# Small constants, the first expert's choice and one weight split in an attention and mixture-of-experts kernel

### What does this kernel compute?

```python
def _attn_ref(r, k, v, w, u):                       # B, H, S, D = 4, 8, 768, 48
    for t in range(S):
        cur = np.einsum('bhd,bhe->bhde', u[None] * kt, vt)
        y[:, :, t] = np.einsum('bhd,bhde->bhe', rt, state + cur)
        state = w[None, :, :, None] * state + np.einsum('bhd,bhe->bhde', kt, vt)

def _moe_ref(x, modality_id, w_gate, modality_bias, w1, w2):   # 3072 tokens, 384 wide, 8 experts, 1024 hidden
    logits = x @ w_gate + modality_bias[modality_id]
    e_idx = np.argmax(logits, axis=1)
    gate_w = softmax(logits)[np.arange(N), e_idx]
    for e in range(E):
        out[mask] = gate_w[mask, None] * (np.maximum(x[mask] @ w1[e], 0.0) @ w2[e])

def _moe2_ref(x, w1, w2, w3, w_out):                # 384 -> 768 -> 384
    h = np.maximum(np.maximum(x @ w1, x @ w2), x @ w3)
    return h @ w_out
```

### What does the change do?

The loads of u, the gate's weights, the bias and the modality move behind the loads of tile 0 (u) and tile 1 (the others), and two of them are laid out contiguously. The token bias is made by VectorE in tile 1 with a predicated copy, and GpSimd makes `fold` and the routing constants later. ScalarE writes the zeros into PSUM, and the decay is turned after the first scores. The count for the first expert is made one tile earlier in another PSUM bank, copied out by VectorE, and TensorE waits for the choice only after the attention. In the slots, ScalarE splits w1 ahead of relu. Cut to its core:

```diff
@@ constants of the attention stage
-START_AT = CB - 1
+START_AT = CB - 2
...
@@ sync (loads)
-            sp.dma_start(u_sb, u.partition_broadcast(P)).then_inc(const_in, 16)
-            sp.wait_ge(wcol_set, 2)
-            for n in range(2):
-                sp.dma_start(wg_sb[DP * n:DP * n + D], w_gate.rearrange("(a n d) e -> n d a e", n=2, d=D)[n]).then_inc(const_in, 16)
-            sp.dma_start(bias_sb, bias.partition_broadcast(P)).then_inc(const_in, 16)
-            sp.dma_start(mod_sb, modality.rearrange("(t p) w -> p t w", p=P)).then_inc(const_in, 16)
+            def load_consts():
+                sp.wait_ge(wcol_set, 2)
+                for n in range(2):
+                    sp.dma_start(wg_sb[DP * n:DP * n + D].rearrange("p a e -> p (a e)"), w_gate[n]).then_inc(wg_in, 16)
+                sp.dma_start(bias_sb, bias.partition_broadcast(P)).then_inc(const_in, 16)
+                sp.dma_start(mod_sb.rearrange("p t w -> p (t w)"), modality).then_inc(const_in, 16)
...
+                if isinstance(i, int) and i == 0:
+                    sp.dma_start(u_sb, u.partition_broadcast(P)).then_inc(u_in, 16)
+                if isinstance(i, int) and i == 1:
+                    load_consts()
@@ gpsimd
-            link(pool.tensor_copy(fold, ident[:, 0:E]))
-            for a in range(1, NPAIR):
-                link(pool.tensor_tensor(fold, fold, ident[:, PART * a:PART * a + E], ALU.add))
             for c in range(1, RING // 2):
                 pool.memset(rkT[:, 2 * c:2 * c + 2], 0.0).then_inc(zeros_set[c], 1)
-            pool.tensor_copy(later_b, later[:, 0, :])
...
-            pool.iota(rank_of, pattern=[[-1, E]], base=E, channel_multiplier=0, allow_small_or_imprecise_dtypes=True)
-            pool.wait_ge(const_in, 80)
-            link(pool.tensor_copy(mod_f, mod_sb[:, :, 0]))
-            for m in range(2):
-                link(pool.tensor_scalar(mod_is[:, m, :], mod_f, float(m), None, ALU.is_equal))
-            for m, dst in enumerate((tok_bias, tok_bias1)):
-                link(pool.tensor_tensor(dst, mod_is[:, m, :].unsqueeze(2).to_broadcast([P, NT, E]),
-                                        bias_sb[:, m, :].unsqueeze(1).to_broadcast([P, NT, E]), ALU.mult))
-            link(pool.tensor_tensor(tok_bias, tok_bias, tok_bias1, ALU.add))
-            pool.engine_nop().then_inc(pool_const, 1)
...
+            def fold_ones():
+                link(pool.tensor_copy(fold, ident[:, 0:E]))
+                for a in range(1, NPAIR):
+                    link(pool.tensor_tensor(fold, fold, ident[:, PART * a:PART * a + E], ALU.add))
+                pool.engine_nop().then_inc(pool_const, 1)
+            def routing_consts():
+                pool.tensor_copy(later_b, later[:, 0, :])
...
+                pool.iota(rank_of, pattern=[[-1, E]], base=E, channel_multiplier=0, allow_small_or_imprecise_dtypes=True)
+                pool.engine_nop().then_inc(pool_const, 1)
...
             bonus_products(0, 2, 2)
+            fold_ones()
...
+                if static and i == 1:
+                    routing_consts()
@@ scalar
-            act.wait_ge(decay_tr, 1)
-            turned_decay = ps[:, PS, :].rearrange("p (q o n s) -> p q o n s", q=2, o=2, n=2)[:, :, :, :, 0:D]
...
+            act.wait_ge(pool_const, 1)
+            flat = later[:, :, :].rearrange("p h t -> p (h t)")
             for n in range(2):
+                act.activation(ps[:, PYT + n, :], flat, ACT.Copy, scale=0.0)
+            act.activation(ps[:, PP, 0:P], ident[:, :], ACT.Copy, scale=0.0)
+            act.activation(ps[:, PKV, :], flat, ACT.Copy, scale=0.0).then_inc(ps_zeroed, 1)
...
-            act.wait_ge(pool_const, 1)
             bonus_diagonal(0, 0)
+            act.wait_ge(decay_tr, 1)
+            turned_decay = ps[:, PYK, :].rearrange("p (q o n s) -> p q o n s", q=2, o=2, n=2)[:, :, :, :, 0:D]
...
             bonus_diagonal(1, 1)
...
+                split_w1(j + 1)
                 relu(j + 1)
-                split_w1(j + 1)
@@ vector
-            dve.memset(ps[:, PYT:PYT + 2, :], 0.0)
-            dve.memset(ps[:, PP, 0:P], 0.0)
-            dve.memset(ps[:, PKV, :], 0.0).then_inc(ps_zeroed, 1)
...
-            dve.tensor_tensor(gk, gT[:, 1], wpow[:, 7, :].unsqueeze(2).to_broadcast([P, NPAIR, P]),
-                              ALU.mult).then_inc(decay_T, 1)
...
+                if isinstance(i, int) and i == START_AT - 2:
+                    link(dve.tensor_copy(count0, ps[:, PL, HALF:HALF + E]))
                 dve.tensor_tensor(logits[:, bass.ds(i, 1), :].rearrange("p a e -> p (a e)"), ps[:, PL, 0:E],
                                   tok_bias[:, bass.ds(i, 1), :].rearrange("p a e -> p (a e)"), ALU.add).then_inc(lg_ready, 1)
...
             scale_rkT(0, 0, 0)
+            dve.tensor_tensor(gk, gT[:, 1], wpow[:, 7, :].unsqueeze(2).to_broadcast([P, NPAIR, P]),
+                              ALU.mult).then_inc(decay_T, 1)
...
-                if static and i == 2:
-                    dve.wait_ge(pool_const, 2)
+                if static and i == 1:
+                    bias_of_tokens()
...
-                if static and i == START_AT:
+                if static and i == START_AT + 1:
                     start_expert()
                 if static and i == START_AT - 1:
                     start_onehot()
+            def bias_of_tokens():
+                dve.wait_ge(const_in, 32)
+                link(dve.tensor_copy(tok_bias, bias_sb[:, 0, :].unsqueeze(1).to_broadcast([P, NT, E])))
+                dve.copy_predicated(tok_bias, mod_sb[:, :, 0].unsqueeze(2).to_broadcast([P, NT, E]),
+                                    bias_sb[:, 1, :].unsqueeze(1).to_broadcast([P, NT, E])).then_inc(bias_ready, 1)
+                dve.wait_ge(bias_ready, 1)
             def start_onehot():
+                dve.wait_ge(pool_const, 3)
...
             def start_expert():
-                dve.wait_ge(count0_done, 1)
-                link(dve.tensor_reduce(mx0[:, 0:1], ps[:, PKV, 0:E], AX_X, ALU.max))
+                link(dve.tensor_reduce(mx0[:, 0:1], count0, AX_X, ALU.max))
@@ tensor
-            pe.wait_ge(pool_const, 1)
-            pe.wait_ge(decay_T, 1)
-            for a in range(NPAIR):
-                last = pe.transpose(ps[:, PS, a * P:(a + 1) * P], gk[:, a, :], ident[:, :])
-            last.then_inc(decay_tr, 1)
-            pe.wait_ge(decay_ready, 1)
-            pe.wait_ge(ps_zeroed, 1)
+            def turn_decay():
+                pe.wait_ge(decay_T, 1)
+                for a in range(NPAIR):
+                    last = pe.transpose(ps[:, PYK, a * P:(a + 1) * P], gk[:, a, :], ident[:, :])
+                last.then_inc(decay_tr, 1)
...
-            def start_count():
-                pe.wait_ge(onehot0_ready, 1)
-                pe.wait_ge(z_ready, CB - 1)
-                pe.matmul(ps[:, PKV, 0:E], ones_b, onehot0, start=True, stop=True).then_inc(count0_done, 1)
...
+                if isinstance(i, int) and i == START_AT - 2:
+                    pe.wait_ge(onehot0_ready, 1)
+                    pe.matmul(ps[:, PL, HALF:HALF + E], ones_b, onehot0, start=True, stop=True)
                 pe.matmul(ps[:, PL, 0:E], lpart[0:PROWS, c % 2, :], fold[0:PROWS, :], start=True, stop=True).then_inc(l_done, 1)
...
+            pe.wait_ge(pool_const, 1)
             scores(0, 0)
+            turn_decay()
+            pe.wait_ge(ps_zeroed, 1)
...
+                if static and i == 1:
+                    pe.wait_ge(wg_in, 32)
...
-                if static and i == START_AT:
-                    start_count()
-                    pe.wait_ge(start_ready, 1)
...
+            pe.wait_ge(start_ready, 1)
             start = pe.value_load(start_i[0:1, 0:1], min_val=0, max_val=E - 1)
@@ kernel (layout of two small inputs)
-        "modality": inputs["moe_modality_id"].view(np.int32).reshape(N, 2),
-        "w_gate": inputs["moe_w_gate"],
+        "modality": inputs["moe_modality_id"].view(np.int32).reshape(NT, P, 2).transpose(1, 0, 2).reshape(P, 2 * NT),
+        "w_gate": inputs["moe_w_gate"].reshape(NPAIR, 2, D, E).transpose(1, 2, 0, 3).reshape(2, D, NPAIR * E),
```

More of the change, by code:

```diff
@@ L143, in attention_moe_kernel @@
         mod_sb = take("mod_sb", [P, NT, 2], I32)
-        mod_f = take("mod_f", [P, NT])
-        mod_is = take("mod_is", [P, 2, NT])
         tok_bias = take("tok_bias", [P, NT, E])
-        tok_bias1 = take("tok_bias1", [P, NT, E])
         logits = take("logits", [P, NT, E])
@@ L150, in attention_moe_kernel @@
         eq0 = take("eq0", [P, 2, E])
+        count0 = take("count0", [P, E])
         onehot0 = take("onehot0", [P, E], BF16)
@@ L227, in attention_moe_kernel @@
         const_in = sem("const_in")
+        u_in = sem("u_in")
+        wg_in = sem("wg_in")
         w_in = sem("w_in")
@@ L233, in attention_moe_kernel @@
         pool_const = sem("pool_const")
+        bias_ready = sem("bias_ready")
         chain = sem("chain")
@@ L263, in attention_moe_kernel @@
         onehot0_ready = sem("onehot0_ready")
```

(53 more changed lines are left out.)

### What did one profiled run look like?

How to read it: one execution, slowest core, us unless ns; L and a number is a source line. 1 busy time by engine, 2 the same in 40 slices (tenths; PEclk the granted TensorE clock), 3 DMA queues, 4 the chain that set the end, 5 groups by cost and what they waited for, 6 DMA issues and landing times.

```text
span 749.4 us, 14947 instructions
## 1 busy us (share of the span) xinstructions
PE 672.5 (90%) x4653; PEld 586.4 (78%) x4654; DVE 291.1 (39%) x545; ACT 253.7 (34%) x552; POOL 226.2 (30%) x256
## 2 busy tenths in 40 slices
PE   1879997038999999899999769999999999999998
PEld 1768886027999999799999648898888988988987
DVE  7989996965222223522222112203212122032020
ACT  2756774224233334433322133213123132131211
POOL 8976781622111111111111063303113033032120
PEclk9989999559999999999999969999999999999999
DMA  7979993236122222622211030010001001100101
GB/s 187 286 227 266 285 314 139 84 106 211 33 63 63 63 63 63 210 63 63 64 43 42 22 84 22 22 43 24 29 34 32 31 31 31 42 21 21 43 0 43
DMA packets 32540, 65.89 MB, mean 88 GB/s; under 512 B 7616, under 2 KB 22080, under 8 KB 32496
## 3 DMA queue, kind: packets, MB, share of 16 engines
q1 hardware_dynamic: 20352, 40.75, 18.3%
q10 hardware_dynamic: 8496, 13.37, 5.6%
q0 software_dynamic: 3648, 11.21, 5.4%
HBM read 49.20 MB, written 16.12 MB: 87 GB/s over the span
## 4 chain that ended last, share of the span: by engine, by line
PE 82%; DVE 6%; issue 4%; POOL 3%; DMA 3%; ACT 1%; ACTq 0%; DVEq 0%; POOLq 0%
PE ps L1264 67%; PE ps L1150 3%; PE ps L1290 3%; PE ps L1180 3%; PE ps L1190 1%; PE ps L1175 1%; PE ps L1255 1%; DMA xg<-x_rows,idx_now 1%; DMA x_rows<-y_sb 1%; PE ps L1316 1%; DVE aT L854 1%; PE ps L1210 1%; PE ps L1197 1%; PE ps L1160 1%; DVE totp L960 1%
## 5 line engine op out<-in xcount | busy, mean ns | idle before, releaser
L1264 PE MATMUL ps<-yTh,minw_hi 128*128 128x512 f32 x324 | 128.8, 397 | 1.3 <-DVE yTl L1101 1.3
L1264 PE MATMUL ps<-yTh,minw_lo 128*128 128x512 f32 x324 | 127.0, 392 | 0.0
L1264 PE MATMUL ps<-yTl,minw_hi 128*128 128x512 f32 x324 | 126.9, 392 | 0.0
L597 POOL TENSOR_TENSOR h2l<-max,h2h 128x512 fp32r<-128x512 f32 x36 | 46.5, 1293 | 202.4 <-ACT h2h L765 202.4
L1108 DVE TENSOR_TENSOR max<-ps,max 128x512 f32<-128x512 f32 x36 | 24.9, 692 | 180.4 <-PE ps L1264 180.4
L1264 PEld LDWEIGHTS ps<-yTh,minw_hi 128*128 128x128 f32 x324 | 61.3, 189 | 13.7 <-issue 1.6
L1264 PEld LDWEIGHTS ps<-yTh,minw_lo 128*128 128x128 f32 x324 | 61.2, 189 | 13.0
L1264 PE MATMUL ps<-w2h,hTh 128*128 x208 | 69.8, 336 | 1.4 <-DVE hTl L1077 1.4
L1264 PEld LDWEIGHTS ps<-yTl,minw_hi 128*128 128x128 f32 x324 | 61.3, 189 | 12.1
L1264 PE MATMUL ps<-w1h,xTh 128*128 (+1 forms) x162 | 67.4, 416 | 3.0 <-ACT xTh L673 2.4
L1264 PE MATMUL ps<-w2h,hTl 128*128 x208 | 69.9, 336 | 0.0
(11 more groups left out here) (188 smaller groups left out, 1187.3 us busy)
## 6 DMA issues: line engine op xcount, KB each, us to landing
rkv_sb<-in_rkv SPq DMA_DIRECT2D x24, 576.0 KB, 6.8
rkT<-in_rk_turned SPq DMA_DIRECT2D x48, 192.0 KB, 4.4
y_rows<-y_sb ACTq DMA_DIRECT2D x26, 192.0 KB, 3.5
x_rows<-y_sb ACTq DMA_DIRECT2D x24, 192.0 KB, 5.6
stage<-in_w SPq DMA_DIRECT2D x9, 512.0 KB, 4.4
out<-o_sb SPq DMA_DIRECT2D x24, 192.0 KB, 1.9
stage<-in_w SPq DMA_DIRECT2D x6, 576.0 KB, 3.9
m_raw<-in_m_in ACTq DMA_DIRECT2D x9, 384.0 KB, 3.5
```

What stands on the lines that cost most here:

```text
L597: pool.tensor_tensor(h2l[:, f, :], max2[:, f % 2, :], h2h[:, f, :].bitcast(F32), ALU.subtract).then_inc(h2lo, 1)
L1264: last = pe.matmul(out_ap, a(k), b(k), start=(k == 0 and n == 0), stop=(k == chunks - 1 and n == 2))
```

### What were the times without the change?

| what | value |
|---|---|
| time, median of 3 runs | 757.57 us |
| the profiled execution | 751.15 us, span 749.4 us |
| TensorE matmuls busy | 672.5 us (90% of the span) |
| VectorE, ScalarE, GpSimd busy | 39%, 34%, 30% of the span |
| attention stage | up to about 127 us |
| expert slots | about 162 to 426 us |
| dense stage | from about 441 us |

### Faster or slower?

New time over old: 0.9953, so close to no change.

The changed kernel took 751.81 us, the median of 20 runs (748.51 to 757.44), against 756.84 us for the kernel before, also in 20 runs (752.37 to 759.67). The ratio is 0.9953, 95% interval 0.9935 to 0.9971: 3.6 us faster (2.2 to 4.9), a little under half of what was forecast. The profiled execution of the changed kernel took 750.08 us with a span of 748.3 us. That is only 1.1 us less than the profiled execution of before (751.15 us), because the latter was faster than every one of the 20 timed runs of its kernel. The two traces must be read with that in mind.

The account below looks back on a forecast made before the run. TensorE, 90% busy over the span, was taken as held by other engines in three stretches; gains of 2 + 3.5 + 2 made 7.5 to 8 us off 757.57, so 749.5 us, range 742 to 755.

Parts of the forecast that it names:

- the first term: At the start: bias and constants leave GpSimd's path, first mask some 3.5 us earlier, 1.5 given back, net 2 us.
- The second term: Choice of the first expert: TensorE's wait and half-clock restart cost nearly 7 us, 3 to 3.5 kept, 3.5 gained.
- the third term: Expert slots, 280 to 340 us: TensorE's 2.0 us loss should vanish with w1 split ahead of relu; 2 us gained.
- What was given back: Tile 1: constants moved onto GpSimd (2 us) and bias onto VectorE (0.9 us), both busy; 1.5 us counted as lost.
- The way to slower: While tiles are fed, loaded GpSimd and VectorE idle TensorE; three gaps with 1.9 us restarts give 761; over 1% slower: 0.04.

### Why was the prediction half right?

The forecast was 749.5 us, 7.5 to 8 us off, as a sum of three terms: 2 us at the start, 3.5 us at the choice of the first expert, 2 us in the expert slots. The measured gain is 3.6 us (2.2 to 4.9). What failed is the first term: a first mask 3.5 us earlier, of which 2 us were to remain, gave 1.0 us in the trace, and the start by itself gave no time at all. The second term was put larger than the runs show. The main cause of the measured gain is the third term: with only the w1 split put ahead of relu, the kernel was 2.6 us faster (1.0 to 4.1), and the three slots around the expert change fell from 30.78 to 28.82 us, just as in the full change. The rest comes from the moved choice, 2.0 us by itself (0 to 4.1), which the traces do not show, and nothing from the start, which by itself was 0.6 us slower (from 1.1 us faster to 2.4 slower). The parts add to about 4 us, near the measured 3.6.

- **The slots, 2 us: right in mechanism and size.** TensorE was busy 58.02 us of the 60 from 280 to 340 us before, and 59.97 after. The split stood behind relu on ScalarE, so VectorE's half of it, the copy of the expert output, and the next step came late. Ahead of relu it fits into time in which ScalarE waited for TensorE.

- **The choice of the first expert, 3.5 us: right in mechanism, and probably put too high.** The prediction took TensorE's wait and its restart at half clock as almost 7 us, and held 3 to 3.5 us of that as kept, because VectorE still makes the choice between masks. By the times 2.0 us were gained (0 to 4.1), so 3.5 is not excluded; the traces show no gain at all. VectorE's small operations for the choice stand in front of the next tile's scaling and mask, whoever waits for their result. They cost about what the wait had cost: four tiles around the choice took 23.04 us before and 22.76 with the w1 split alone, which has the old choice, and 22.87 in the changed kernel and 24.20 with the choice moved alone, against 16.16 in the next batch. A stop of 1.35 to 1.51 us inside one product, which also stands in the trace with the expert given, is in the last three of these four and not in the first; without it they are 23.0 and 21.4 with the old choice, 21.4 and 22.8 with the moved one (the profile with the new start alone, which has the old choice too, took 26.2 us, with tiles 6 and 7 at half clock). The wait of 4.88 us turned into mask waits of 0.77, 0.23 and 2.23 us and the same product at half clock (1.95 us in place of 1.08). With the expert given as a constant, and those operations left out, the four tiles took 19.35 us, that stop included, and the kernel gained 4.9 us more. The prediction counted ten small operations, about 4 us; they are eleven, 3.8 us in the profile of before and 4.4 in that of the changed kernel.

- **The start, 2 us: this failed.** The prediction had the first mask 3.5 us earlier, because tiles 0 and 1 would land in 6.6 us at 290 GB/s. It came 1.0 us earlier than in the profile of before, and 1.6 and 2.0 us earlier than in two other profiles of the old order. The rate was read from the one profile of before, which was the fastest of its kind: from 8 to 36 us other profiles of the old order moved 253 and 254 GB/s, and those of the new order 230 to 240. The prediction's 1.92 MB (1.97 by the sizes of the loads) also left out u, 0.20 MB in front of tile 1. The first of these loads was issued at 3.26, and tile 1, whose bonus sum the first mask waits for, was taken up at 15.82, against 15.94 before: its landing had hardly moved.

- **What was given back, 1.5 us: all of the start was.** The prediction put this on GpSimd and VectorE, loaded with constants, and counted 2 us on GpSimd. The routing constants did take 2.0 us there (31.81 to 33.84), but the fold, a small matrix for the gate's sums that GpSimd now makes in front of tile 3 (22.60 to 24.71), took 2.1 us more, and the prediction had left it out. With r and k of tiles 1 to 5 left out of the loads, so that GpSimd waited for none of tiles 2 to 5, these constants alone took the lead away: GpSimd was 2.1 us ahead of the old start at tile 2, level at tile 3 and 1.3 us behind at tile 5, and of TensorE's lead of 2.1 us at the first product 0.4 us was left at tile 5. With full loads the arrival of the tiles is a second limit: in the changed kernel GpSimd waited for the loads of tiles 1, 2 and 4 (2.28, 1.74 and 0.95 us), and with the new start alone tile 0 was taken up 1.9 us earlier than in a kernel with the old order, tile 4 only 1.2 us. How much either limit weighs with full loads is not shown. The kernels with lighter loads had medians 2.0 us apart and intervals that overlap, so they do not show either how much time the tiles' arrival costs.

- **The way to slower** that was named (three more gaps at half clock) did not come, in times at least: the kernel with the new start alone was as fast as before. The profile of its slowest execution (758.66 us) showed part of it, waits for the mask of 0.74 and 1.96 us and the products of tiles 1 and 7 at half clock (1.95 us each). But these products did not fall to half clock behind those waits: TensorE was at half clock already in tile 0, and again from its wait of 3.66 us for the choice on.

### What carries over to other kernels?

When one engine waits for a result of another, look at what the producer does not do meanwhile: taking the wait away pays only if the producer was not itself on the path to the next thing the waiter needs. Where the queues are saturated, cost the stretch by its bytes over the rate of several executions, and not of the fastest: here the new order brought the first tile 1.9 us earlier and the fifth 0.5 to 1.2 us. And when constants move from the start to between the tiles, count every one of them, at the time it takes there: the three operations of the fold took 0.76 us at the start and 1.84 us between the tiles. Work fits for nothing where an engine already waits for an earlier product of the same step, as the weight split did ahead of relu.

### What did the runs show of the hardware?

The rate of full queues from 8 to 36 us was 287, 253 and 254 GB/s in three profiles with the same loads, at a DMA share of 1.02 or 1.03 each, and 230, 240 and 236 in three with the new order. Tile 3 was taken up at 22.17 in the first and at 25.52 in the third, 3.4 us apart. The times of one kernel on the device spread over 7 us (752.37 to 759.67).

In five of the eight profiles TensorE stopped inside a group of independent matmuls that wait for nothing that the program or the profile shows, at the same place each time, six recorded matmuls into the attention product of tile 4. TensorE's timeline of the changed kernel:

```profile
41.72 0.64 PE L1195 MATMUL ps<-aT,rkv_sb 128*48 128x128 f32 x6
43.88 0.70 PE L1195 MATMUL ps<-aT,rkv_sb 128*48 128x128 f32 x9 [1.51 <-issue]
```

It took 1.51 us here, 1.35 with the w1 split alone, 1.43 with the choice moved alone, 1.53 with the expert given, and 0.53 with lighter loads and the new start. It was absent in the kernel before (287 GB/s) and in its lighter version, and with the new start alone (240 GB/s) there is no idle row, though that product took 1.5 us in place of 1.08. So the rate of the loads does not sort these cases. A fetch of instructions that queues behind the tile loads would fit, and the page of the profile lists instruction queues, but no run tested it. The Trainium skill, page "Runtime: NRT & Kernel Launch", section "Instruction fetch mechanics", says that a sequencer refills its instructions in blocks over a DMA queue of its own and that crossing a block is mostly hidden; if these stops are such refills, then 0.5 to 1.5 us of them were not hidden in these traces.

TensorE's granted clock fell to 1.2 GHz behind a wait for the mask of 2.23 us as well as behind one of 4.88 us for the choice: the attention product behind either took 1.95 us, against 1.08 at 2.4 GHz. Behind the wait of 4.88 us the scores were slow at once (2.08 us, against 1.16), behind that of 2.23 us they were not. The clock did not fall behind the mask waits of 0.77 us in the changed kernel, 1.18 us with the expert given and 1.96 us with the new start alone.
